# One TensorE transpose of the identity in front of the first t product of each tile

## The diff under test

Where a tile's first pair of t products is reached, behind the same waits, TensorE transposes the 128 x 128 float32 identity into the first 128 columns of the first of the two banks. The product that follows starts a new sum in that bank and overwrites what the transpose wrote. No wait and no semaphore is added, and nothing reads the transposed identity. That is 25 more transposes in the program's run.

```diff
                     wait(pe, relu_lo_set, a.pairs(-1) if s is not None and s <= SPREAD else a.pairs())
+                    if a.pair == 0:
+                        pe.transpose(t_banks(a)[:, 0, 0:128], ident[:], ident[:])
                     for k in range(2):
                         mm = pe.matmul(t_banks(a)[:, k, :], hw[:, 2 * a.pair + k], a_t[:, a.slot, 0:a.width()],
                                        start=True, stop=True)
```

## The program it belongs to

```python
def mab(q, kv):
    s = scale * (q @ kv.transpose(0, 2, 1))
    s = s - s.max(-1, keepdims=True)
    a = np.exp(s)
    a /= a.sum(-1, keepdims=True) + 1e-09
    return a @ kv
h = mab(I, x)
y0 = mab(x, h)
...
t = y0 @ w_in                                   # first layer
g = np.maximum(t, 0.0) + alpha * np.minimum(t, 0.0)
y1 = g @ w_out
...
u = y1 @ w_in2                                  # second layer
out = (u * np.cos(u)) @ w_out2
```

## Where the time went without the edit

| | before |
|---|---|
| median of 3 runs | 995.47 us |
| lowest, highest run | 991.28, 995.7 us |
| the profiled execution: its time, its span | 992.81 us, 991.1 us |
| TensorE (PE) busy | 971.1 us, 98% |
| TensorE weight loads (PEld) busy | 772.4 us, 78% |
| VectorE (DVE), ScalarE (ACT), GpSimd (POOL) busy | 785.3, 793.1, 523.9 us |
| granted TensorE clock, mean | 0.997 |

### One profiled run, no edit

One profiled execution on the slowest core, in us unless ns is written; L12 is line 12 of the kernel. 1 busy time (PEld: TensorE's weight loads), 2 busy tenths in 40 slices (PEclk: granted clock), 3 DMA queues, 4 the chain that ended last, 5 costly groups with the idle time before them and its releaser, 6 DMA issues.

```text
span 991.1 us, 14110 instructions
## 1 busy us (share of the span) xinstructions
PE 971.1 (98%) x4524; PEld 772.4 (78%) x4524; DVE 785.3 (79%) x782; ACT 793.1 (80%) x884; POOL 523.9 (53%) x278
## 2 busy tenths in 40 slices
PE   8899999999999999999999999999999999999996
PEld 5657778788788778788787788788887788888885
DVE  5777787788788788788788788788788788788775
ACT  4368888888888888888888888888878888888885
POOL 0464655554565465455555554555455455555565
PEclk9999999999999999999999999999999999999999
DMA  9300001001001001001001001001001000000000
GB/s 333 98 1 11 11 12 22 11 12 21 11 11 21 11 11 21 11 11 21 11 11 21 11 11 21 11 11 21 9 12 21 8 13 19 10 15 13 4 11 15
DMA packets 73835, 23.24 MB, mean 23 GB/s; under 512 B 58048, under 2 KB 69456, under 8 KB 73552
## 3 DMA queue, kind: packets, MB, share of 16 engines
q1 hardware_dynamic: 73728, 22.87, 9.6%
q10 hardware_dynamic: 80, 0.02, 0.0%
HBM read 10.61 MB, written 6.39 MB: 17 GB/s over the span
## 4 chain that ended last, share of the span: by engine, by line
PE 95%; DVE 2%; ACT 1%; issue 1%; DMA 1%; POOL 0%; SPq 0%; DVEq 0%; ACTq 0%
PE y_ps L405 18%; PE y_ps L400 18%; PE y_ps L401 18%; PE u_ps L400 9%; PE u_ps L405 9%; PE u_ps L401 9%; PE t_ps L563 9%; PE y_ps L460 1%; PE u_ps L430 1%; DMA x_nat<-in_x 1%; PE u_ps L484 1%; PE y_ps L583 1%; PE t_ps L418 1%; PE u_ps L418 0%; DVE relu_lo L900 0%
## 5 line engine op out<-in xcount | busy, mean ns | idle before, releaser
L1040 POOL TENSOR_TENSOR gate_lo<-gate,gate_hi 128x1024 fp32r<-128x1024 f32 (+1 forms) x199 | 469.0, 2357 | 416.3 <-ACT gate_hi L712 416.3
L692 ACT ACTIVATE turns<-u_ps 128x1024 int32<-128x1024 f32 (+1 forms) x198 | 200.0, 1010 | 150.2 <-PE u_ps L405 150.1
L881 DVE SCALAR_TENSOR_TENSOR angle<-turns,u_ps 128x1024 f32<-128x1024 int32 (+1 forms) x198 | 236.9, 1197 | 94.8 <-ACT turns L692 91.6
L926 DVE SCALAR_TENSOR_TENSOR gate<-u_ps,angle 128x1024 f32<-128x1024 f32 (+1 forms) x197 | 238.0, 1208 | 73.5 <-ACT angle L686 71.3
L900 DVE SCALAR_TENSOR_TENSOR relu_lo<-t_ps,relu_hi 128x1024 fp32r<-128x1024 f32 (+1 forms) x195 | 232.1, 1190 | 2.8 <-ACT relu_hi L698 2.8
L686 ACT ACTIVATE angle<-angle 128x1024 f32<-128x1024 f32 (+1 forms) x200 | 207.6, 1038 | 0.9 <-DVE angle L881 0.7
L712 ACT ACTIVATE gate_hi<-gate 128x1024 fp32r<-128x1024 f32 (+1 forms) x199 | 206.8, 1039 | 1.2 <-DVE gate L926 1.1
L698 ACT ACTIVATE relu_hi<-t_ps 128x1024 fp32r<-128x1024 f32 (+1 forms) x195 | 194.6, 998 | 4.2 <-PE t_ps L563 4.2
L400 PE MATMUL y_ps<-relu_hi,wo_hi 128*128 128x512 f32 (+1 forms) x402 | 156.9, 391 | 0.0
L400 PE MATMUL y_ps<-gate_hi,wo_hi 128*128 128x512 f32 (+1 forms) x398 | 155.7, 392 | 0.8 <-DVE out_stage L871 0.8
L400 PE MATMUL u_ps<-y_hi,wi_hi 128*128 128x512 f32 (+1 forms) x396 | 155.1, 392 | 1.1 <-DVE gate L926 1.0
(11 more groups left out here) (141 smaller groups left out, 766.0 us busy)
## 6 DMA issues: line engine op xcount, KB each, us to landing
out<-out_stage SPq DMA_DIRECT2D x96, 64.0 KB, 2.2
x_nat<-in_x SPq DMA_DIRECT2D x11, 512.0 KB, 9.1
a_t<-a_turned SPq DMA_DIRECT2D x352, 16.0 KB, 1.8
wi<-in_moe_w_in SPq DMA_DIRECT2D x2, 1024.0 KB, 15.3
x_nat<-in_x SPq DMA_DIRECT2D x2, 256.0 KB, 2.7
a_t<-a_turned SPq DMA_DIRECT2D x12, 8.0 KB, 1.7
x_nat<-in_x SPq DMA_DIRECT2D x1, 96.0 KB, 10.8
out<-out_stage SPq DMA_DIRECT2D x4, 24.0 KB, 1.9
```

The lines of the kernel that those rows point to most:

```text
L692: act.activation(turns[:, c.ring, :, 0:c.width()], u_banks(c), ACT.Identity, bias=0.25).then_inc(turns_set, 1)
L881: dve.scalar_tensor_tensor(out=angle[:, c.ring, :, 0:wide], in0=turns[:, c.ring, :, 0:wide], scalar=0.25, in1=u_banks(c), op0=ALU.subtract ...
L926: dve.scalar_tensor_tensor(out=gate_of(e), in0=u_banks(e), scalar=TWO_PI, in1=angle[:, e.ring, :, 0:e.width()], op0=ALU.mult, op1=ALU.mult ...
L1040: pool.tensor_tensor(lo[:, 0:n], gate_of(g)[:, 0:n], hi[:, 0:n], ALU.subtract).then_inc(gate_lo_set, 1)
```

## A guess before measuring

The prediction took TensorE to bound the kernel. Transposes of 2.7 us plus 0.5 us for partly exposed loads gave about 3.2 us, so 995.47 + 3.2 = 998.7 us, range 994.5 to 1002.5 us.

## Timing with the edit

The kernel needs nearly the same time, 0.23% more.

The changed kernel took 996.66 us (median of 20 runs, 993.77 to 998.63), the kernel before 994.68 us (median of 20 runs, 991.28 to 995.98). The ratio is 1.0023 with a 95% interval of 1.0014 to 1.0032: slower by 2.3 us (1.4 to 3.2 us), within half a per cent. (The two medians by themselves differ by 2.0 us.)

The account below looks back on a forecast made before the run.

Parts of the forecast that it names:

- TensorE bounds the kernel: Whole kernel: 95% of the chain that ended last is TensorE's work; its delay in each tile's first step counts.
- A transpose costs 0.11 us: Each tile's first t products: one added transpose at the head's pitch, 25 x 0.11 = 2.7 us.
- The step already paid an open weight load: Tile's first t product: load seemingly exposed after 0.26 us of idleness, two products 0.57 us; transpose's load replaces it.
- 0.02 us more a tile, 0.5 us: Product behind the transpose: load partly exposed, mostly within the 0.11 us pitch; allowance 0.02 us per tile, 0.5 us.
- A slower kernel, 0.22 us a tile: Transpose and product behind: both loads paid, type change costs; 25 x 0.22 = 5.5 us, 1001.0 us; slower by over 0.5%: 0.29.
- No price for the bank: Bank written by the transpose, overwritten by the product: the prediction's sum has no term for it.
- The rival's price: Strongest way to a slower kernel: 0.11 us for the transpose and another 0.11 for the product's load, per tile.

## Looking back

### Why the prediction was right, and what in it was not

The cause: a short TensorE instruction in a row of long products costs the time of one weight load. A tile is worked through in 8 steps. In the first of them the transpose stands behind a product of 512 columns (a u product, for the second layer) and ahead of two more (the t products, for the first layer). In these rows each load begins as the instruction ahead of it begins. Behind a long product that hides it: the products follow one another at 0.23 us. Behind the transpose it does not: the t product's load begins with the transpose, and the next load follows 0.11 us later. That step went from 0.71 to 0.82 us. From the first tile's product with lin (one such product a tile) to the last tile's, 23 transposes added 2.5 us, 0.11 us each, and the kernel became slower by 2.3 us (1.4 to 3.2).

That a load is enough for this price was shown by what was put in the transpose's place: over the same stretch 32 columns of float32r cost 2.5 us, 128 columns 2.4 us, the transpose 2.5 us, but 512 columns 5.2 us and two instructions of 32 columns 5.3 us. A time that is flat from 32 to 128 columns, doubles with a second short instruction and rises with the columns only when they are many is the larger of one load and the columns. What is not separated is the transpose's own columns. They are float32, and at the 0.43 us that a float32 instruction of 512 columns takes ahead of the first tile, 128 of them are 0.11 us by estimate, as long as the load beside which they run.

- *TensorE bounds the kernel, so what it does there comes through in full.* Right. The 0.11 us of the step arrive in the time from tile to tile (37.57 to 37.67 us before, 37.68 to 37.78 us after). The wait for VectorE's relu_lo (the low part of the relu, which frees the banks) one step later took nothing of it back: 0.26 us of idleness before and after.
- *A transpose costs 0.11 us, the pitch of four transposes in the head (the work ahead of the first tile), 25 x 0.11 = 2.7 us.* Right in size, 0.11 us each. But the two figures need not be the same thing. In the head the pitch seems to go with the float32 columns: two transposes of 96 columns, behind loads of the same 128 columns of weights, start 0.09 us apart and not 0.11. In the tile's first step 32 columns of float32r had the same price as the transpose, by the load of the product behind. That a load and 128 float32 columns take the same time here is a coincidence that the forecast profited from.
- *The step already paid an open weight load behind a wait for relu_lo, which the transpose's load would take over.* Wrong. The rows that this rested on are those of the tile's second step; the lin product that follows them marks it, since its stage runs one step behind. (The 0.57 us there are 0.33 us for the first product and 0.23 us for the second, not 0.32 and 0.25.) In the first step both t loads were hidden, and the t products stood 0.23 us apart. There the transpose's load is hidden too, and it is the product's that comes into the open. One load is open either way, so the sum was right by luck in this. Put in front of the second step's t products, the place that those rows show, the transpose cost 2.0 us over 24 tiles, 0.08 us each.
- *0.02 us more a tile, 0.5 us, for the part of the load that sticks out of the 0.11 us.* Not there: 0.11 us is all that a transpose added. With the term the sum came to 3.2 us, the upper end of the interval, where 2.3 us were measured. The forecast time, 998.7 us, lies 2.0 us above the measured median; 0.8 us of that is the reference, since the median of the 3 runs at hand (995.47 us) was above that of 20 (994.68 us).
- *A slower kernel, 0.22 us a tile, if both loads are paid and the change of type costs as well.* It did not come. Only one load is open, and float32r in place of the float32 transpose at the same 128 columns changed the step by 0.01 us. The rival's price was that of two short instructions in a row.
- *No price for the bank that the transpose writes and the product overwrites.* Right. Writing the transpose to the other bank left the step at 0.82 us, so the overwriting itself costs nothing that can be seen.

The page "TensorE: Matmul & The Clock Gate" of the Trainium skill, section "LDWEIGHTS (loading the stationary operand)", gives a weight load as its number of columns divided by 1.2 GHz. By that figure 128 columns would be an estimated 107 ns. This case agrees for the loads of products: 0.10 to 0.11 us from one exposed load to the next. It does not for those of the float32 transposes, which are shorter: 0.14 against 0.19 us in the records, and the two transposes of 96 columns, each with a load of 128, start 0.09 us apart. The same page, section "Step-by-step: what each phase is for", says that loads are pulled ahead of matmuls still under way; here the identity's load starts 0.01 us behind the start of the u product before it.

### What to carry to other kernels

Where TensorE is the limit and every weight load is hidden under a long product, price an inserted short instruction by one weight load (0.10 to 0.11 us here for 128 columns of weights; narrower weights were not tried), whatever its width, up to the width at which its columns take longer. A float32 transpose of 128 columns is at that width already (an estimated 0.11 us for its columns). It costs half a 512-column float32r product, not a quarter. Before a price is read from a step of a software pipeline, find out which step it is by the instructions beside it and the lag of their stage: two steps of the same line can wait for different things. And before a difference is divided by a count, count what lies in the stretch: here 23 transposes, not 24 or 25.

### What the runs showed of the hardware that was not expected

- The cost of a short float32r matmul is flat: 0.11 us at 32 columns and 0.10 us at 128, but 0.23 us at 512.
- Float32 columns take about twice as long as float32r ones: instructions of 512 columns start 0.43 us apart in the head, 0.23 us in the tiles.
- Going from float32r to a float32 transpose and back added at most 0.01 us to what 128 columns of float32r cost (0.82 against 0.81 us for the step).
- Behind a wait that leaves the engine empty the transpose added 0.06 us, and 0.11 us where its own load was hidden. The difference is as large as that between the recorded loads of a product and of a transpose, 0.19 and 0.14 us; no run tested that this is the reason.
- The head of the program, the same in all kernels, differs from execution to execution by more than the effect: the first t products of the profiled executions start between 44.1 and 48.7 us. A stretch of one trace (864.7 against 867.2 us) shows the 2.5 us that the spans, 991.1 and 992.1 us, hide.
